# A fused attention and mixture-of-experts kernel: GpSimd's long low parts wait for a unit's fifth block product, and the experts' C22 is split one unit later

## What was changed

GpSimd's first low part of a unit `u` (and with it the two behind it) also waits until TensorE has finished M7, the fifth block product, of unit `u - 1`, which is the unit then in work. The high and low part of an expert unit's C22 are moved from its own end into the next unit: on ScalarE behind the snapshot of M6, on VectorE behind C11 and ahead of the first accumulator step (`take_sum(u, 0)`). In the MLP, too, VectorE's work on C21 and C22 of the unit before now comes ahead of `take_sum(u, 0)`.

```diff
@@ gpsimd
             def first_low(u):
                 r = raw1[:, u % 2].rearrange("p k c -> p (k c)")
                 pool.wait_ge(b_hi, u + 1)
+                if u >= 2:
+                    pool.wait_ge(m_done, PRODUCTS * (u - 1) + M7 + 1)
@@ scalar, step(u)
                 take_x2(u, 2)
-                if u >= 1 and mlp(u - 1):
-                    rest_high(u - 1, C21)
+                if u >= 1:
+                    if mlp(u - 1):
+                        rest_high(u - 1, C21)
                     rest_high(u - 1, C22)
...
                 if not mlp(u):
                     rest_high(u, C21)
-                    rest_high(u, C22)
 
             for u in range(UNITS):
                 step(u)
+            rest_high(UNITS - 1, C22)
@@ vector, step(u)
                 gates(u, 2)
+                if u >= 1:
+                    if mlp(u - 1):
+                        leaky22(u - 1)
+                        take_rest(u - 1, C21)
+                    take_rest(u - 1, C22)
                 take_sum(u, 0)
-                if 1 <= u and mlp(u - 1):
-                    leaky22(u - 1)
-                    take_rest(u - 1, C21)
-                    take_rest(u - 1, C22)
...
                     else:
                         take_rest(u, C21)
-                        take_rest(u, C22)
```

## The program it belongs to

```python
kv = einsum('bhsd,bhse->bhde', k, v); o = einsum('bhsd,bhde->bhse', q, kv)
x = rearranged(o / sqrt(mean(o*o, -1) + 1e-6) * g_norm)      # (2304, 512)

h = x @ w_in                                                  # d_ff 2048
x = (max(h, 0) + alpha * min(h, 0)) @ w_out

P = exp(x @ w_gate - max)                                     # (2304, 8)
for _ in range(8):
    P /= P.sum(1) + 1e-9; P /= P.sum(0) + 1e-9; P *= 2304 / 8
out = sum(P[:, e:e+1] * (max(x @ w1[e], 0) @ w2[e]) for e in range(8))   # w1 (512, 1024), w2 (1024, 512)
```

## The kernel as it stood

| | before |
|---|---|
| time, median of 3 (range) | 2067.57 us (2065.04 to 2068.68) |
| the profiled execution | 2066.72 us, span 2064.9 us |
| TensorE busy | 1994.0 us (97%) |
| VectorE, ScalarE, GpSimd busy | 929.6 (45%), 822.5 (40%), 1188.8 us (58%) |
| TensorE busy of each 60 us, 180 to 660 us | 52.98, 58.96, 52.44, 56.24, 54.62, 52.98, 58.84, 58.49 us |
| TensorE busy of each 60 us, 660 to 2040 us | 60.00 us |
| GpSimd's low parts, mean of one | w1: 1899 ns and 2429 ns; w2: 2479 ns |
| first snapshot of two MLP units in a row | 329.59 and 347.32 us |
| first snapshot of two expert units in a row | 1303.03 and 1318.67 us |

### Its profile

One profiled execution on the slowest core, in us unless ns is written; L12 is line 12 of the kernel. 1 busy time (PEld: TensorE's weight loads), 2 busy tenths in 40 slices (PEclk: granted clock), 3 DMA queues, 4 the chain that ended last, 5 costly groups with the idle time before them and its releaser, 6 DMA issues.

```text
span 2064.9 us, 25748 instructions
## 1 busy us (share of the span) xinstructions
PE 1994.0 (97%) x10204; PEld 1781.7 (86%) x10204; DVE 929.6 (45%) x1390; ACT 822.5 (40%) x1414; POOL 1188.8 (58%) x858
## 2 busy tenths in 40 slices
PE   7889999998999999999999999999999999999999
PEld 6777787887888898898888889889888888988888
DVE  4777767677547333324443223333343333223332
ACT  5734333434443334334444333433443433343342
POOL 3255565456465656656665665665666566566562
PEclk9999999999999999999999999999999999999999
DMA  9512211121122222222232221222213222222221
GB/s 231 116 41 62 62 62 45 58 61 62 42 62 62 79 65 62 70 73 62 62 112 62 62 81 63 62 71 72 62 62 113 62 62 80 63 62 73 71 62 41
DMA packets 174983, 146.41 MB, mean 71 GB/s; under 512 B 9728, under 2 KB 141840, under 8 KB 174864
## 3 DMA queue, kind: packets, MB, share of 16 engines
q1 hardware_dynamic: 174144, 144.74, 23.6%
q10 hardware_dynamic: 720, 0.03, 0.0%
HBM read 140.01 MB, written 4.72 MB: 70 GB/s over the span
## 4 chain that ended last, share of the span: by engine, by line
PE 87%; DVE 7%; ACT 3%; issue 2%; DMA 0%; ACTq 0%; DVEq 0%
PE ps L965 15%; PE ps L964 15%; PE ps L963 15%; PE ps L940 13%; PE ps L942 13%; PE ps L943 13%; DVE hh L690 3%; PE ps L864 1%; DVE neg L672 1%; PE ps L979 1%; DVE ps L675 1%; DVE ps L702 1%; ACT hh L539 1%; PE ps L874 1%; DVE x_parts L665 1%
## 5 line engine op out<-in xcount | busy, mean ns | idle before, releaser
L427 POOL TENSOR_TENSOR w1l<-raw,w1h 128x768 fp32r<-128x768 f32 x120 | 227.9, 1899 | 743.5 <-ACT w1h L518 743.5
L963 PE MATMUL ps<-w2h,hh 128*128 128x512 f32 x1440 | 563.4, 391 | 28.5 <-DVE hh L690 28.5
L940 PE MATMUL ps<-ring_parts,w1h 128*128 128x384 f32 x1680 | 568.2, 338 | 14.5 <-DVE c L702 8.3
L965 PE MATMUL ps<-w2h,hh 128*128 128x512 f32 x1440 | 572.1, 397 | 0.0
L964 PE MATMUL ps<-w2l,hh 128*128 128x512 f32 x1440 | 569.4, 395 | 0.0
L943 PE MATMUL ps<-ring_parts,w1l 128*128 128x384 f32 x1680 | 563.8, 336 | 0.0
L940 PEld LDWEIGHTS ps<-ring_parts,w1h 128*128 128x128 f32 x1680 | 317.0, 189 | 55.9 <-issue 13.7
L539 ACT ACTIVATE hh<-ps 128x384 fp32r<-128x384 f32 x240 | 118.3, 493 | 585.7 <-DVE ps L702 494.9
L963 PEld LDWEIGHTS ps<-w2h,hh 128*128 128x128 f32 x1440 | 270.9, 188 | 68.9 <-DVE hh L690 34.5
L942 PE MATMUL ps<-x_parts,w1h 128*128 128x384 f32 x960 | 324.3, 338 | 0.0
L965 PEld LDWEIGHTS ps<-w2h,hh 128*128 128x128 f32 x1440 | 270.3, 188 | 57.7
(11 more groups left out here) (97 smaller groups left out, 1971.4 us busy)
## 6 DMA issues: line engine op xcount, KB each, us to landing
raw<-in_moe_w SPq DMA_DIRECT2D x384, 256.0 KB, 3.4
raw<-in_moe_w_in SPq DMA_DIRECT2D x48, 256.0 KB, 3.9
raw<-in_moe_w_out SPq DMA_DIRECT2D x48, 256.0 KB, 2.9
qkv<-in_q SPq DMA_DIRECT2D x16, 288.0 KB, 7.3
qkv<-in_k SPq DMA_DIRECT2D x16, 288.0 KB, 7.0
qkv<-in_v SPq DMA_DIRECT2D x16, 288.0 KB, 8.7
out<-acc SPq DMA_DIRECT2D x12, 192.0 KB, 2.5
out<-acc SPq DMA_DIRECT2D x12, 128.0 KB, 2.5
```

What stands on the lines that cost most here:

```text
L427: nc.gpsimd.tensor_tensor(w1l[:, u % 2, B22:T1, :].rearrange("p m c -> p (m c)"), r[:, KW:4 * KW], w1h[:, u % 2, B22:T1, :].rearrange("p m ...
L940: nc.tensor.matmul(bank, wh, xh, start=i in (M1, M2, M5) and kt == 0, stop=False, skip_group_check=True)
L963: nc.tensor.matmul(ps[:, t, :], hi, wh, start=opens_sum(u) and i == 0, stop=False)
L965: last = nc.tensor.matmul(ps[:, t, :], lo, wh, start=False, stop=closes_sum(u) and i == 1)
```

## On the chip

Change in run time: -2.6%.

The changed kernel takes 2013.57 us (median of 4, 2012.17 to 2013.97) against 2066.31 us for the kernel before on the same chip, a ratio of 0.9744 (95% interval 0.9727 to 0.9761): 52.7 us faster. The profiled executions took 2013.75 us and 2066.72 us, with spans of 2011.9 and 2064.9 us at the same granted clock, 0.997.

What follows compares the result with a forecast made beforehand. TensorE was taken to bound the kernel, never idle from 660 us on. Waits of 43.0 us would go, about 4 us were put back, leaving 39 us off 2067.6: 2028.5 us, between 2021 and 2043.

Steps and rivals of the forecast that it cites:

- TensorE's waits for VectorE in the MLP units: In the first 24 of 120 units, TensorE's idle time waiting for VectorE's low parts and block sums would go: 43.0 us.
- three waits of 43.0 us: TensorE's idle rows in the MLP units, waiting for VectorE's low parts and block sums: 28.5 + 8.3 + 6.2 us.
- The expert units gained nothing: Expert units, 15.64 us each without idle TensorE, would gain nothing, their TensorE being full already.
- GpSimd's later block still fits: GpSimd's 6.81 us of work, starting about 5 us later, would end 1.2 us before the next unit's first second product.
- The chain 2 us longer: GpSimd's chain outlasting its rows would make w2's low part 0.8 us late in some 118 units: +94 us, 2123 us.
- the size of the stalls: MLP units' gain, taken as TensorE's idle waits for VectorE: 43.0 us, less about 4 us put back, leaving 39 us.
- The 4 us put back for the gate and for units with two splits: Estimated loss in transition units with two splits, gate normalisation steps and later accumulator copies: about 4 us off the gain.
- The moved C22: An expert unit's C22 split before GpSimd's block in the next unit; expert units were to gain nothing.

## Looking back

### Why the gain was foreseen and its size was not

Units are counted from 0, and a unit's length is the time from its first snapshot to the next unit's.

**The main cause.** In 19 of the 24 MLP units GpSimd's long low parts (1.9 to 2.5 us each) ran just where VectorE makes the low parts of C21 and C22. While a long GpSimd instruction runs, a VectorE operation with both inputs in SBUF does not proceed; it waits for that instruction's end. The pair took 4.20 us instead of 1.03 in a unit with a stall of 1.62 us, and TensorE waited for it: these 19 units took 17.1 to 19.2 us instead of 15.64. The other five, in which TensorE also turns the MLP's output, took 19.2 to 20.1 us before and after. GpSimd's wait for the fifth block product puts its block behind the pair. It is shown from two sides: with that wait alone, applied only in the MLP's stretch, the kernel takes 2014.5 us (ratio 0.9747), and with GpSimd's instructions cut into pieces of 256 elements and nothing moved, 2014.7 us (0.9746), against 2013.6 us for the whole change (0.9744).

**The forecast that TensorE's waits for VectorE in the MLP units would go: right.** Of the three waits of 43.0 us, 3.9 are left. The expert units gained nothing from unit 33 on, as forecast: 15.64 us before and after.

**The forecast that GpSimd's later block still fits: right.** It begins 3.5 us later in an MLP unit and 5.5 us later in an expert unit, where about 5 had been forecast. In one MLP unit it began at 330.12 and ended at 336.91, 6.79 us for the 6.81 forecast. TensorE first needs the low part of w2 some 0.85 us after the next unit's first snapshot, at 338.16; 1.25 us were left where 1.2 had been forecast. The chain 2 us longer, by which the kernel could have become slower, did not come.

**The step that failed: the size of the stalls, taken as the sum of TensorE's recorded idle time.** The forecast added 28.5, 8.3 and 6.2 us of idle, took the 43.0 us as all that there was to win, and put 4 back. But a stall costs more than its idle row says: from unit 1 to 25 TensorE's idle time fell from 38.2 us to nothing, and its busy time by another 12.4 us (407.3 to 394.9) for the same 2048 matmuls at the same granted clock, together 50.6 us. TensorE's matmuls overlap: in steady work one starts every 0.17 or 0.23 us and is recorded for 0.33 to 0.40 us. At a stall the last one runs out for 0.17 us more before "idle" begins, and the first ones behind it are recorded longer (0.50 instead of 0.39 us) and start farther apart. In the kernel before:

```profile
337.57 0.34 PE L943 MATMUL ps<-ring_parts,w1l 128*128 128x384 f32 x1
339.53 0.50 PE L963 MATMUL ps<-w2h,hh 128*128 128x512 f32 x1 [1.62 <-DVE hh L690]
339.87 0.39 PE L964 MATMUL ps<-w2l,hh 128*128 128x512 f32 x1
340.10 0.39 PE L965 MATMUL ps<-w2h,hh 128*128 128x512 f32 x1
```

The start is 1.79 us late (1.96 instead of 0.17) and the next matmul follows after 0.34 us instead of 0.23: 1.90 us lost for a row of 1.62. The unit is 2.09 us longer (17.73 - 15.64). Most of the remaining 0.19 us lies at 346.00, where a matmul starts 0.32 us behind the one before it instead of 0.23, and the next one 0.25 us later instead of 0.17; as the earlier one is recorded until 346.08, no row shows idle time there at all.

Over the span TensorE's idle time fell by 39.5 us (70.9 to 31.4) and its busy time by 13.5 us; together that is the 53.0 us of the span. That the idle time fell by just the 39 us forecast is luck: the 43.0 us held 4.2 us of unit 0, which is still filling its pipeline and waits as long after (1.89 and 2.05 us), and the 4 us had been put back for other reasons.

The forecast had the better measure in hand, the difference of the unit lengths: 2.09 us times 24 units is 50.2 us, against the 50.6 measured. That this comes so close is partly luck too: six units lost about 2.1 us, nine with two sums or splits 3.5 us, four 1.5 us, and five next to nothing.

**The 4 us put back for the gate and for units with two splits: wrong in sign.** The stretch of the gate became 3.8 us shorter. Units 25 and 28 got 2.0 and 3.6 us faster, unit 29 got 1.12 us slower (17.26 for 16.14) and unit 32 0.67 us. Most of the gain is TensorE's clock: behind the waits in units 25 and 28 of the kernel before, the granted clock was 0.50 (1.2 of 2.4 GHz) for some 3.4 us each, and a 512-column matmul started every 0.43 us instead of 0.23. With GpSimd's wait in the MLP's stretch alone, TensorE waited as long in these two units (1.16 us; 0.64 and 0.87 us), its clock stayed at 1.00, and they took 21.48 and 18.16 us instead of 23.06 and 19.72. So about 3.1 us are the clock. The rest of what these two units gained is shorter waits. In unit 25 the accumulator's copy no longer stands behind C22's low part, and TensorE waits 0.69 us for it instead of 1.16. In unit 28 both waits are gone; the gate's small steps met GpSimd less (the multiplication by the row's inverse took 415 ns in the mean instead of 1347). Unit 32 is slower only in the kernels that keep the block behind M7 in the expert units; how much of unit 29 is the late block's doing is not shown, as it took 16.79 us with GpSimd's work in pieces and no late block. The MLP units with two splits all ran at 15.64 us.

**The moved C22.** The forecast gave it no gain, and the runs agree. Together with VectorE's new order, and without GpSimd's wait, it makes the kernel 25.8 us slower (2092.8 us, ratio 1.0122): C22's low part then stands beside GpSimd's early block and takes 2.25 us in one unit read instead of 0.55, and the accumulator's copy in two MLP units stands behind the held pair (8.8 us). Of the whole, some 10 us by estimate is TensorE's clock, granted at 0.91 to 0.93 in six units, these two among them. The wait in all units without it gives 2020.1 us, 6.5 us behind the whole change, lost in the gate's units. About 1.8 of them are again the clock, 0.91 in one unit. It repairs what the wait costs there, and nothing of it is needed when the wait is left out of the expert units.

**On the pages.** The Trainium skill, "SBUF — State Buffer", sections "SBUF: two separate sides" and "Who interferes with whom", says that VectorE and GpSimd hold a pair of SBUF ports exclusively for a whole instruction, that a VectorE instruction with two SBUF inputs contends with a GpSimd instruction that reads SBUF, and that one with at most one SBUF input, outside the two-port modes, does not. By that rule the traces agree: 2.75 us for 0.55 beside a GpSimd part of 2.38 us, and 0.54 us unchanged for the sum that reads PSUM. It also says that a `tensor_reduce` never contends on this chip; the gate's column reduction agrees: without GpSimd's wait, in unit 27, it took 0.43 us from 610.02 on, as when alone, while a GpSimd instruction ran from 609.78 to 612.20.

### What to carry to other kernels

Price a stall by the length of the repeated unit with and without it (17.73 against 15.64 us here), not by TensorE's idle rows (1.62 us), and compare an operation's duration with its shortest one in the trace: a VectorE operation that takes 2.75 us in one place and 0.55 in another is waiting inside its busy time. If GpSimd has long SBUF instructions beside VectorE's on a tight path, try to cut them into short ones first: pieces of 256 elements gave 52 us here with no change of order, for 142 us more of busy time on GpSimd, which had it to spare (58% busy before, 66% after). A wait that moves such a block has to be placed by what VectorE does at that moment; one block product earlier (2053.3 us), about 39 of 52.7 us were gone.

### What the runs showed of the hardware

- VectorE gets in between two GpSimd instructions that follow each other without a pause: its wait is the rest of one instruction, 2.2 us behind parts of 1024 elements, about 0.5 us behind pieces of 256 (1000 ns mean for the low part of 0.55), though GpSimd had more work queued in both.
- The hold works both ways. GpSimd's 256-element difference that comes while VectorE's 768-element split is being done takes 1.46 us instead of 0.74, and its w2 part 3.09 instead of 2.40 us.
- A very small operation pays as much as a large one: a `tensor_scalar` of 18 elements a partition, 0.18 us when alone, took 1.86 us behind GpSimd.
- Having all operands in SBUF isn't enough to be held: in the kernel before, a `reciprocal` with one SBUF input took its 0.20 us from 613.37 on, inside a GpSimd instruction that ran from 612.52 to 614.36, while the `tensor_scalar` above, which has one SBUF input too, was held.
- The same waits of TensorE cost more or less by what its clock does next. Behind waits of 0.64 and 0.87 us in unit 28 the granted clock fell to 0.50 in the kernel before (19.72 us) and stayed at 1.00 with the wait in the MLP's stretch alone (18.16 us); behind 1.62 us in an MLP unit it stayed at 1.00. What decides it is not shown here, and one trace of each kernel was taken. A unit's length should be read beside its granted clock.
